# Splitting the copy of finished output banks between ScalarE and VectorE in a fused attention and MoE kernel

**Profiler page.** One profiled execution on the slowest core, in us unless ns is written; L12 is line 12 of the kernel. 1 busy time (PEld: TensorE's weight loads), 2 busy tenths in 40 slices (PEclk: granted clock), 3 DMA queues, 4 the chain that ended last, 5 costly groups with the idle time before them and its releaser, 6 DMA issues.

```text
span 1095.3 us, 13642 instructions
## 1 busy us (share of the span) xinstructions
PE 1084.9 (99%) x4919; PEld 906.6 (83%) x4919; DVE 856.9 (78%) x1360; ACT 645.8 (59%) x1091; POOL 2.2 (0%) x9
## 2 busy tenths in 40 slices
PE   9899999999999999999999999999999999999998
PEld 7788878888888888788898888888888888888897
DVE  5869998777777877887888887887887887787665
ACT  5556667677676555655665655655655655555544
POOL 0000000000000000000000000000000000000000
PEclk9899999999999999999999999999999999999999
DMA  9720024334323101102101001101101101100100
GB/s 383 309 96 20 20 69 165 109 133 162 115 96 105 39 1 34 39 1 77 58 20 39 34 1 39 39 1 39 39 1 39 39 1 34 39 1 1 39 1 34
DMA packets 24194, 68.76 MB, mean 63 GB/s; under 512 B 2240, under 2 KB 7360, under 8 KB 22464
## 3 DMA queue, kind: packets, MB, share of 16 engines
q1 hardware_dynamic: 24128, 67.91, 17.4%
HBM read 55.58 MB, written 12.32 MB: 62 GB/s over the span
## 4 chain that ended last, share of the span: by engine, by line
PE 90%; DVE 4%; ACT 2%; DMA 1%; issue 1%; SPq 0%; ACTq 0%; DVEq 0%
PE y_ps L462 44%; PE x_ps L438 22%; PE z_ps L438 11%; PE p_ps L438 6%; PE s_ps L401 2%; PE p_ps L430 2%; DVE acc L890 2%; DMA v_stage<-v_t 1%; PE s_ps L381 1%; DVE h L866 1%; ACT h L646 1%; DVE h L874 1%; PE y_ps L430 1%; DVE g_lo L881 1%; ACT y_stage L667 0%
## 5 line engine op out<-in xcount | busy, mean ns | idle before, releaser
L646 ACT ACTIVATE h<-x_ps,sigma 128x512 f32<-128x512 f32 (+1 forms) x384 | 261.1, 680 | 301.4 <-PE x_ps L438 288.1
L462 PE MATMUL y_ps<-g_hi,w_hi 128*128 128x512 f32 (+1 forms) x768 | 296.9, 387 | 0.0
L462 PE MATMUL y_ps<-g_hi,w_lo 128*128 128x512 f32 (+1 forms) x768 | 296.1, 386 | 0.0
L462 PE MATMUL y_ps<-g_lo,w_hi 128*128 128x512 f32 (+1 forms) x768 | 296.0, 385 | 0.0
L656 ACT CAST g_hi<-h 128x512 fp32r<-128x512 f32 (+1 forms) x384 | 234.3, 610 | 82.5 <-DVE h L874 75.4
L874 DVE SCALAR_TENSOR_TENSOR h<-h,small_sb 128x512 f32<-128x512 f32 (+1 forms) x384 | 273.8, 734 | 0.0
L866 DVE SCALAR_TENSOR_TENSOR h<-z_ps,sigma,h 128x512 f32<-128x512 f32 (+1 forms) x192 | 141.7, 738 | 150.9 <-ACT h L646 150.8
L881 DVE TENSOR_TENSOR g_lo<-h,g_hi 128x512 fp32r<-128x512 f32 (+1 forms) x384 | 250.1, 672 | 6.6 <-ACT g_hi L656 6.6
L462 PEld LDWEIGHTS y_ps<-g_hi,w_hi 128*128 128x128 f32 x768 | 144.2, 188 | 29.3 <-DVE g_lo L881 1.1
L462 PEld LDWEIGHTS y_ps<-g_hi,w_lo 128*128 128x128 f32 x768 | 144.2, 188 | 27.5
L462 PEld LDWEIGHTS y_ps<-g_lo,w_hi 128*128 128x128 f32 x768 | 144.2, 188 | 27.0
(11 more groups left out here) (98 smaller groups left out, 874.6 us busy)
## 6 DMA issues: line engine op xcount, KB each, us to landing
rows_t<-qk_t SPq DMA_DIRECT2D x32, 376.0 KB, 3.8
stage<-qk SPq DMA_DIRECT2D x10, 1024.0 KB, 15.0
v_stage<-v_t SPq DMA_DIRECT2D x20, 512.0 KB, 4.5
y_t<-y_stage SPq DMA_DIRECT2D x20, 512.0 KB, 2.8
pair<-qk SPq DMA_DIRECT2D x17, 512.0 KB, 5.6
scratch<-w_in SPq DMA_DIRECT2D x12, 256.0 KB, 5.5
late<-qk SPq DMA_DIRECT2D x2, 1024.0 KB, 15.6
y_stage<-w_out SPq DMA_DIRECT2D x4, 512.0 KB, 4.3
```

Of the source, the lines that this page charges most:

```text
L462: product = nc.tensor.matmul(y_ps[t][oc][:, 0:H], w_part[:, j, ws], g_part[:, k, 0:H], start=jp == 0 and k < 2 and w_part is w_hi and g_pa ...
L646: nc.scalar.mul(h[:, k, 0:H], X[:, 0:H], sigma[:, j:j + 1]).then_inc(x_copied, 1)
```

**Timings so far.**

| what | value |
|---|---|
| measured time, median of 3 | 1098.5 us (1096.39 to 1098.96) |
| profiled execution, its own time | 1097.32 us |
| its span | 1095.3 us |
| TensorE (PE) busy | 1084.9 us, 99% of the span |
| VectorE (DVE) busy | 856.9 us, 78% |
| ScalarE (ACT) busy | 645.8 us, 59% |
| granted TensorE clock, mean | 0.996 of full speed |
| L667 and L756, `y_stage<-y_ps` on ScalarE | 46 and 2 copies, median 590 and 558 ns |
| PE waits, `x_ps` L438 for ACT `h` L646 | 0.9 us in total, 3 times |
| PE waits, `z_ps` L438 for DVE `h` L866 | 0.4 us in total, once |
| DMA, last stores | 0.92 MB, between 340 and 412 GB/s while they run |

**Task.**

```python
def _attn_ref(q, k, v, tau):                      # q, k, v: (2, 6016, 256)
    qn = q / (np.linalg.norm(q, axis=1, keepdims=True) + 1e-06)
    kn = k / (np.linalg.norm(k, axis=1, keepdims=True) + 1e-06)
    s = kn.transpose(0, 2, 1) @ qn / tau          # 256 x 256 per batch
    s = s - s.max(-1, keepdims=True)
    a = np.exp(s)
    a /= a.sum(-1, keepdims=True) + 1e-09
    return (v @ a).astype(np.float32)

def _moe_ref(x, w_in, w_out, alpha):              # x: (12032, 256), d_ff 2048
    h = x @ w_in
    g = np.maximum(h, 0.0) + alpha * np.minimum(h, 0.0)
    return (g @ w_out).astype(np.float32)

# reference: _moe_ref(_attn_ref(q, k, v, tau).reshape(12032, 256), w_in, w_out, alpha)
```

**Change tried.** Of the two banks of each half, ScalarE now copies bank 0 and VectorE copies bank 1. VectorE counts its copies in a semaphore of its own, and those who waited for both banks (TensorE before it begins the banks again, SyncE before it stores a half) wait for both semaphores. VectorE's copy of half 0 stands behind the last `slope` of the tile's first group and ahead of its two `split_g_lo`; that of half 1 stands at the head of the second group, ahead of `add_part(G, Y, 0)`. After the last group VectorE takes bank 1 of both halves.

```diff
             def store(T, t):
-                sp.wait_ge(y_copied, 2 * CC * T + CC * (t + 1))
+                sp.wait_ge(y_copied, 2 * T + t + 1)
+                sp.wait_ge(y_copied_dve, 2 * T + t + 1)
...
             for oc in range(CC):
-                sp.wait_ge(y_copied, 2 * CC * (ALL - 1) + CC + oc + 1)
+                if oc == 0:
+                    sp.wait_ge(y_copied, 2 * ALL)
+                else:
+                    sp.wait_ge(y_copied_dve, 2 * ALL)
                 sp.dma_start(y_v[:, oc, n0:n0 + H], y_stage[:, 1, oc, 0:H]).then_inc(y_stored[1], 16)
...
-                        pe.wait_ge(y_copied, 2 * CC * (T - 1) + CC * (t + 1))
+                        pe.wait_ge(y_copied, 2 * (T - 1) + t + 1)
+                        pe.wait_ge(y_copied_dve, 2 * (T - 1) + t + 1)
...
-                for oc in range(CC):
-                    nc.scalar.copy(y_stage[:, t, oc, 0:H], y_ps[t][oc][:, 0:H]).then_inc(y_copied, 1)
+                nc.scalar.copy(y_stage[:, t, 0, 0:H], y_ps[t][0][:, 0:H]).then_inc(y_copied, 1)
...
             act.wait_ge(y_stored[1], 16 * (ALL - 1))
-            for oc in range(CC):
-                if oc == 0:
-                    act.wait_ge(half_done, 1)
-                else:
-                    act.wait_ge(down_done, 4 * GROUPS)
-                nc.scalar.copy(y_stage[:, 1, oc, 0:H], y_ps[1][oc][:, 0:H]).then_inc(y_copied, 1)
+            act.wait_ge(half_done, 1)
+            nc.scalar.copy(y_stage[:, 1, 0, 0:H], y_ps[1][0][:, 0:H]).then_inc(y_copied, 1)
...
+            def take_y_dve(T, t):
+                H = half_width(T)
+                dve.wait_ge(down_done, 4 * (JP * T + JP - 1) + 3 + t)
+                if T == 0:
+                    dve.wait_ge(w_lo_ready, FJ)
+                else:
+                    dve.wait_ge(y_stored[t], 16 * T)
+                nc.vector.tensor_copy(y_stage[:, t, 1, 0:H], y_ps[t][1][:, 0:H]).then_inc(y_copied_dve, 1)
...
                 T, jp = G // JP, G % JP
+                if jp == 1 and T > 0:
+                    take_y_dve(T - 1, 1)
                 dve.wait_ge(y_done, G + 1)
...
                 slope(G, 3)
+                if jp == 0 and T > 0:
+                    take_y_dve(T - 1, 0)
                 split_g_lo(G, 1)
                 split_g_lo(G, 2)
...
             split_g_lo(GROUPS - 1, 3)
+            take_y_dve(ALL - 1, 0)
+            take_y_dve(ALL - 1, 1)
```

More of the change, by code:

```diff
@@ L213, in build @@
         y_copied = sem("y_copied")
+        y_copied_dve = sem("y_copied_dve")
         dve_step = sem("dve_step")
```

**After the run.** Run time stayed within half a per cent, down by 0.2%.

| | before | after |
|---|---|---|
| median, 11 runs each | 1097.63 us (1096.0 to 1098.96) | 1095.13 us (1093.81 to 1096.78) |
| ratio to before | | 0.998, 95% interval 0.9972 to 0.9989 |
| profiled execution, its span | 1095.3 us | 1093.1 us |
| start of TensorE's last matmul | 1090.90 us | 1088.99 us |
| span less the end of that matmul | 4.1 us | 3.8 us |

The change wins about 2.5 us, 0.2% (by the interval 1.2 to 3.1 us), clear of the noise and within 0.3%. The predicted 1098.2 us is 3.1 us too high, outside the range. Of that 0.9 us is the time before, whose median was 1098.5 us over three runs and 1097.63 us over eleven; 2.2 us is gain that was not foreseen. The last row (1088.99 - 168.65 against 1090.90 - 168.42 us) says where it lies: 2.1 us inside the loop over the groups, and 0.3 us after the last matmul.

The account below looks back on a forecast made before the run. TensorE, busy for 99% of the span, was taken to bound the kernel. With 0 at the boundaries and 0.2 to 0.4 us at the end, 1098.5 less 0.3 gave 1098.2 us, range 1096.2 to 1100.0.

Parts of the forecast that it names:

- ScalarE is not what TensorE waits for: At tile boundaries, taking one copy of about 0.54 us per half off ScalarE gains nothing: eleven boundaries times zero.
- No wait for the copied banks is listed: Output banks: no TensorE wait for their copies is listed, so changing the copies wins only at the end, or loses.
- The boundaries on VectorE: At tile boundaries two copies, 1.2 to 1.3 us, fill 1.12 us of idle time; g_lo shifts 0.2 us at most.
- the way to the slower side: Late g_lo holds ScalarE's next h and TensorE, 6.6 us over 11 boundaries, 1105 us; slower by over 0.3%: chance 0.07.
- The end: After the last group, copies side by side send half 0's store about 0.4 us sooner; gain 0.2 to 0.4 us.

**Why the prediction was wrong.**

The prediction said no measurable change, 1098.2 us, and the ratio came out at 0.998 (0.9972 to 0.9989), 1095.13 us: the direction and the class of within 0.3% were right, the size was not, and the time fell outside the range.

**The main cause.** The gain is made at the tile boundaries and not at the end, and about 0.8 us of it is an accident of program position, told further down. With the copies split at the eleven boundaries alone the kernel took 1095.22 us (ratio 0.998, 0.9972 to 0.9989), as long as with the whole change; with the copies split after the last group alone it took 1097.29 us (ratio 1.0001, 0.9992 to 1.001). What the second copy on ScalarE cost there is best seen in the second groups of tiles 1 and 2. ScalarE worked 3.52 us without a pause from one `h` to the next, TensorE's matmul waited for the second `h`, and it started 0.62 us after its predecessor where 0.23 us is usual. With one copy less the work took 3.04 us and the gap was gone, 0.49 us at each of the two places, 0.97 us together. All other effects of the split on TensorE's waits nearly cancel: 0.8 us won in small steps and 0.8 us lost at one boundary.

**"ScalarE is not what TensorE waits for", so the eleven boundaries were put at zero: this step failed.** It was argued from TensorE's 99% busy time, from the small listed waits, and from one boundary, near 695 us, where ScalarE has nothing but the ordinary work. At the boundaries of tiles 1 and 2 ScalarE also casts a pair of rows of the second batch (1.07 us) and there the second copy stood in the way. The profile before did list it: three waits of `x_ps` for ScalarE's `h`, 0.9 us in all, were added up and then left out of the sum. Two of them, 0.47 us, are these; the third, 0.45 us at 142.01 us in the first tile, has no copy near it and was still there after the change. And a listed wait understates its price: 0.24 us of idle time went with 0.49 us of later starts, since the matmuls after it ran late too.

**"No wait for the copied banks is listed", so nothing is to be won from them: also wrong, though small.** At five ordinary boundaries the second matmul into the freed banks started 288 to 298 ns after the first instead of 226 to 227 ns. At the one near 696 us the copies had ended 0.2 us ahead of the first, with the change 0.5 us ahead. This is 0.07 us a time, 0.35 us in all, and 0.14 us more at the two boundaries with 448 wide matmuls; it stands in no list of waits. The steps came back when the boundaries alone were split and not when the end alone was; that the banks' later release caused them is argued and was not tried by itself.

**The boundaries on VectorE: right for the ordinary ones, wrong for one.** Two copies of 0.68 us each (0.6 to 0.65 us had been estimated) went into 1.12 us of idle time, and the `g_lo` of block 3 kept its place against TensorE. The Trainium skill, page "VectorE: DVE Perf Modes", section "Why PSUM operands drop a tier", caps fp32 operands from PSUM at the slowest rate. VectorE's copy takes 683 ns in the median where ScalarE's takes 578 in this trace; no run here has such a copy at another rate. Near 614 us VectorE has just mixed a part of the second weight matrix, its copy ended at 614.77 us, and TensorE stood still for it; the change loses 0.78 us there in two gaps. The second of the two gaps is the mechanism that had been named as the way to the slower side, a late `g_lo` that holds ScalarE's next `h` (0.39 us), at one boundary instead of eleven; the first, TensorE waiting for the copy itself (0.35 us), had not been named. With this one copy left on ScalarE the first gap was gone and the second one longer (0.83 instead of 0.71 us), though ScalarE was idle 0.34 us there until VectorE had mixed the weights. That kernel took 1094.68 us (ratio to before 0.9972, 0.9962 to 0.9981); its interval overlaps that of the full split.

**The end: right.** 0.2 to 0.4 us had been forecast, and the time behind the last matmul fell by 0.3 us, from 4.1 to 3.8. The store of half 0 went out 0.29 us sooner, counted from the end of the last matmul, where 0.4 had been forecast.

**What was not in the sum at all.** In the kernel before VectorE starts three additions 0.35 us late, at 307.05, 916.18 and 1008.44 us, and TensorE's next `z_ps` waits for each, 0.80 us in all. They were absent after the change. With nothing changed but seven idle waits ahead of VectorE's loop all three went too, and one came at 730.76 us in their place (1097.35 us, ratio 0.9993, 0.9984 to 1.0002). In every kernel whose VectorE program was unchanged up to the end of the loop they came at the same three instructions. So about 0.8 of the 2.1 us is an accident of where VectorE's instructions lie and no merit of the split. What in that position costs the 0.35 us was not found out.

**Either move of work within ScalarE alone did not do it.** With ScalarE's cast of v put behind the critical `h` in the two loaded groups and all copies left to it, the first gap vanished and one of 0.76 us came at the next `x_ps`; the time stayed at 1097.82 us (ratio 0.9999, 0.999 to 1.0008). With the squares of those groups moved to others the first gap stayed, since they stand behind that `h`; 0.27 us was won behind it at each place, and the kernel took 1096.36 us (ratio 0.9993, 0.9985 to 1.0002), no sure gain. The two runs fit a group that holds half a microsecond too much for ScalarE. Moving the squares out and the cast back together was not tried, so it stays open whether the two gaps need a second engine at all.

Last, the time before was itself 0.9 us lower over eleven runs than over the three that the prediction started from.

**What to carry to other kernels.**

A saturated engine can still be waiting in the few places where a helper engine carries extra work, so price a change of the helper at its most loaded stages, one by one, and not at a typical one. Where the difference sought is a thousandth of the time, set the start of each matmul against its twin in the other trace: delays of a tenth of a microsecond stand in no list, and a wait listed as 0.24 us cost 0.49 us. Repeat the comparison with a kernel whose own loop is unchanged but whose instructions lie elsewhere, as that alone can bring or take 0.8 us here. When two engines share a job that returns every tile, look at each boundary for what else stands there; here the traces show one boundary of eleven at which the copies on VectorE held TensorE up, by 0.78 us in two gaps.

**What the runs showed of the hardware.**

- A matmul that waits costs more than its idle time: 0.24 us of idle time ahead of `x_ps` at 174.79 us moved the start by 0.40 us and the next one by 0.09 us more. A matmul that did not wait started 0.23 us after its predecessor, 0.16 us ahead of the predecessor's end as the trace shows it, and this overlap is lost as well.
- The position of the instructions in VectorE's program costs time by itself: 0.35 us at three places before that held TensorE up and, with the same code lying seven instructions further on, at one other place. The places were the same in the three other kernels in which VectorE's loop was the same, and others in the kernels in which it was not. The Trainium skill, page "Runtime: NRT & Kernel Launch", section "Instruction fetch mechanics", says that engines fetch their instructions in blocks and that the cost of crossing from one to the next is mostly hidden. These late starts may be crossings that are not hidden, but no run here shows what they are.
- Traces of one and the same loop differ by 0.3 to 0.5 us (922.5 and 922.2 us; 920.3 and 920.8 us), so that a step of a tenth of a microsecond counts only where it comes back at the same matmul in several traces.
